# Reordering the attention and feed-forward steps: accumulators read ahead of the gate, a third chunk done early, weights in seven smaller staging parts

## The edit

- `read_acc`, ScalarE's copy of the three accumulators, stands ahead of the gate of its iteration, and the first `down` of a tile waits for one accumulator at a time, in place of all three.
- On VectorE the mask comes ahead of state, scan and scale in its iteration.
- A chunk begins at `4 * s - 6` and its x is split 8 iterations later, in place of `4 * s - 5` and 7: the same iteration for the x, one iteration earlier for the rest.
- Chunk 2's attention is done ahead of the first feed-forward iteration.
- Staging has seven parts of two blocks, in place of three of four; the loads and splits at the start are ordered anew.
- `y` has two slots, with a semaphore each, and each half of it is moved once it is read.

```diff
-HSLOT, GSLOT, STAGES = 3, 4, 3
-WCH = 4
+HSLOT, GSLOT, STAGES = 3, 4, 7
+WCH = 8
-X_AT = 7
+X_AT = 8
-    return 4 * s - 5
-BEGUN = {begins(s): s for s in range(2, CHUNKS)}
+    return 4 * s - 6
+BEGUN = {begins(s): s for s in range(3, CHUNKS)}
-        y = sb("y", [P, W])
+        y = sb("y", [P, 2, W])
# SyncE, move_y and the order of the loads
-                sp.wait_ge(y_ready, s + 1)
                 wait(sp, xlo_ready, s - 1)
                 for half in range(2):
+                    sp.wait_ge(y_ready, 2 * s + half + 1)
...
+            move_y(0)
             load_weights(0, 2)
-            move_y(0)
+            load_weights(0, 3)
+            move_y(1)
+            load_weights(0, 4)
+            load_weights(0, 5)
+            load_weights(1, 0)
+            move_y(2)
             load_chunk(3)
-            move_y(1)
             load_values(3)
-            load_weights(0, 3)
-            load_weights(1, 0)
             load_weights(1, 1)
+            load_weights(0, 6)
+            load_weights(1, 2)
+            load_weights(0, 7)
+            load_weights(1, 3)
             load_chunk(4)
-            move_y(2)
             load_values(4)
-            load_weights(1, 2)
+            load_weights(1, 4)
+            load_weights(1, 5)
             load_chunk(5)
             move_y(3)
             load_values(5)
-            load_weights(1, 3)
+            load_weights(1, 6)
+            load_weights(1, 7)
# TensorE, down and the start
-                if m == 0:
-                    wait(pe, res_ready, n * KD)
                 for c in range(KD):
+                    if m == 0 and n > 0:
+                        pe.wait_ge(res_ready, (n - 1) * KD + c + 1)
...
             att_values(1)
+            att_scores(2)
+            att_values(2)
# ScalarE
             for it in range(LAST):
                 n, m = divmod(it, MT)
+                if m == LAG and n > 0:
+                    read_acc(n - 1)
                 if n < N1:
                     gate(it)
                 else:
                     read_h(it)
                 if it > IT2:
                     split_g(it - 1)
-                if m == LAG and n > 0:
-                    read_acc(n - 1)
-                if (s := chunk_at(it, X_AT)) is not None:
-                    att_x(s)
...
-                if it < MPC:
-                    split_weights(0, 3 * MPC + it)
-                if n == 0:
-                    split_weights(1, m)
+                if it < 8:
+                    split_weights(0, 8 + it)
+                if 0 < it <= MT:
+                    split_weights(1, it - 1)
...
+                if it == 2:
+                    att_x(2)
+                if (s := chunk_at(it, X_AT)) is not None:
+                    att_x(s)
# VectorE, ahead of the loop
             att_mask(1)
-            for m in range(MPC):
+            att_scan(2)
+            att_decay(2)
+            att_scale(2)
+            att_state(1)
+            att_keep(2)
+            for m in range(2):
                 split_weights(0, m)
             att_x(0)
-            att_state(1)
-            for m in range(MPC, 2 * MPC):
+            att_mask(2)
+            for m in range(2, 4):
                 split_weights(0, m)
             att_x(1)
+            att_state(2)
+            for m in range(4, 8):
+                split_weights(0, m)
# VectorE, in the loop
-                if (s := chunk_at(it, X_AT)) is not None:
-                    att_x(s)
+                if (s := chunk_at(it, 3)) is not None:
+                    att_mask(s)
                 if (s := chunk_at(it, 5)) is not None:
                     att_state(s)
...
-                if (s := chunk_at(it, 3)) is not None:
-                    att_mask(s)
```

More of the change, by code:

```diff
@@ L136, in build @@
         mid_loaded = [sem(f"mid_loaded{i}") for i in range(2)]
-        mid_stored, out_stored, y_moved = sem("mid_stored"), sem("out_stored"), sem("y_moved")
+        mid_stored, out_stored = sem("mid_stored"), sem("out_stored")
+        y_moved = [sem(f"y_moved{i}") for i in range(2)]
         const_set, blank_set, ones_set = sem("const_set"), sem("blank_set"), sem("ones_set")
@@ L203, in move_y @@
             def move_y(s):
-                sp.wait_ge(y_ready, s + 1)
                 wait(sp, xlo_ready, s - 1)
                 for half in range(2):
+                    sp.wait_ge(y_ready, 2 * s + half + 1)
                     rows = slice(half * HP, half * HP + HD)
-                    sp.dma_start(x_new[half * HD:(half + 1) * HD, s % 2, :, :], y[rows, 0:KD * P]).then_inc(y_moved, Q)
+                    sp.dma_start(x_new[half * HD:(half + 1) * HD, s % 2, :, :],
+                                 y[rows, s % 2, 0:KD * P]).then_inc(y_moved[s % 2], Q)
                     to = 2 * HD + half * HD // 3
-                    sp.dma_start(x_new[to:to + HD // 3, s % 2, :, :], y[rows, KD * P:W]).then_inc(y_moved, Q)
+                    sp.dma_start(x_new[to:to + HD // 3, s % 2, :, :],
+                                 y[rows, s % 2, KD * P:W]).then_inc(y_moved[s % 2], Q)
             def load_weights(use, c):
@@ L304, in att_scores @@
                 pe.wait_ge(qq_ready, s + 1)
-                wait(pe, y_ready, before(s))
+                wait(pe, y_ready, 2 * before(s))
                 for p in range(PAIRS):
@@ L416, in att_y @@
             def att_y(s):
-                room = room_of(s)
+                room, slot = room_of(s), s % 2
                 act.wait_ge(y_done, s + 1)
-                wait(act, y_moved, s * MOVES * Q)
-                act.activation(room.pairs(y[0:HD, :]), room.a[0:HD, :, :], ACT.Copy)
-                act.activation(room.pairs(y[HP:HP + HD, :]), room.b[HP:HP + HD, :, :], ACT.Copy).then_inc(y_ready, 1)
+                wait(act, y_moved[slot], s // 2 * MOVES * Q)
+                for row, bank in ((0, room.a), (HP, room.b)):
+                    act.activation(room.pairs(y[row:row + HD, slot, :]), bank[row:row + HD, :, :],
+                                   ACT.Copy).then_inc(y_ready, 1)
             def att_x(s):
-                act.wait_ge(y_moved, (s + 1) * MOVES * Q)
+                act.wait_ge(y_moved[s % 2], (s // 2 + 1) * MOVES * Q)
                 wait(act, up_done, tiles_to_ring(s) * MT)
@@ L462, in _ @@
             att_y(0)
-            for m in range(MPC):
+            for m in range(4):
                 split_weights(0, m)
             att_kk_tok(1)
-            for m in range(MPC, 2 * MPC):
-                split_weights(0, m)
             att_y(1)
             att_x(0)
-            for m in range(2 * MPC, 3 * MPC):
+            att_kk_tok(2)
+            for m in range(4, 6):
                 split_weights(0, m)
             att_x(1)
+            att_y(2)
+            for m in range(6, 8):
+                split_weights(0, m)
             for it in range(LAST):
                 n, m = divmod(it, MT)
+                if m == LAG and n > 0:
+                    read_acc(n - 1)
                 if n < N1:
@@ L488, in _ @@
                     att_y(s)
-                if it < MPC:
-                    split_weights(0, 3 * MPC + it)
-                if n == 0:
-                    split_weights(1, m)
[L493 to L498, removed]
+                if it < 8:
+                    split_weights(0, 8 + it)
+                if 0 < it <= MT:
+                    split_weights(1, it - 1)
+                if IT2 - MT < it <= IT2:
+                    split_weights(2, (it - 1) % MT)
+                if IT2 < it <= IT2 + MT:
+                    split_weights(3, (it - 1) % MT)
+                if it == 2:
+                    att_x(2)
+                if (s := chunk_at(it, X_AT)) is not None:
+                    att_x(s)
             split_g(LAST - 1)
```

## The program it belongs to

```python
def _attn_ref(q, k, v, alpha):
    for t in range(S):
        state = alpha[:, :, t, :, None] * state + np.einsum('bhd,bhe->bhde', k[:, :, t], v[:, :, t])
        y[:, :, t] = np.einsum('bhd,bhde->bhe', q[:, :, t], state)
    return y
def _moe_ref(x, w_in, w_out):
    h = x @ w_in
    sp = np.where(h > 20.0, h, np.log1p(np.exp(np.minimum(h, 20.0))))
    return (h * np.tanh(sp)) @ w_out
def _moe2_ref(x, w_in, w_out):
    h = np.maximum(x @ w_in, 0.0)
    return h * h @ w_out
```

## Where the time went without the edit

| | |
|---|---|
| time, median of 3 runs | 957.54 us (956.13 to 958.26) |
| the profiled execution's own time | 952.22 us |
| its span | 950.5 us |
| TensorE (PE) busy | 903.0 us, 95% |
| VectorE (DVE) busy | 382.6 us, 40% |
| ScalarE (ACT) busy | 310.8 us, 33% |
| mean granted TensorE clock | 0.99 |
| PE share of the chain that ended last | 88% |

### Profiler output for the unedited kernel

How to read it: one execution, slowest core, us unless ns; L and a number is a source line. 1 busy time by engine, 2 the same in 40 slices (tenths; PEclk the granted TensorE clock), 3 DMA queues, 4 the chain that set the end, 5 groups by cost and what they waited for, 6 DMA issues and landing times.

```text
span 950.5 us, 13193 instructions
## 1 busy us (share of the span) xinstructions
PE 903.0 (95%) x5340; PEld 755.9 (80%) x5340; DVE 382.6 (40%) x669; ACT 310.8 (33%) x616; POOL 2.1 (0%) x11
## 2 busy tenths in 40 slices
PE   5888999999999999999989999899899899899898
PEld 5788988888888888888878788788788788788786
DVE  6655563344443344432223345333233243243222
ACT  4434333334233333332333433322322222222222
POOL 0000000000000000000000000000000000000000
PEclk9889999999999999999999999999999999999999
DMA  8422423110320311121132130010100100000000
GB/s 273 143 94 91 151 68 101 51 50 30 113 85 24 117 50 51 46 63 39 70 133 67 34 100 0 27 41 1 66 1 1 67 1 1 33 1 1 34 0 34
DMA packets 30988, 55.96 MB, mean 59 GB/s; under 512 B 3664, under 2 KB 16208, under 8 KB 30928
## 3 DMA queue, kind: packets, MB, share of 16 engines
q1 hardware_dynamic: 30928, 55.13, 17.8%
HBM read 40.96 MB, written 9.44 MB: 53 GB/s over the span
## 4 chain that ended last, share of the span: by engine, by line
PE 88%; ACT 3%; DMA 3%; issue 2%; DVE 2%; SPq 1%; ACTq 0%; DVEq 0%
PE acc_ps L372 40%; PE up_ps L354 13%; PE up_ps L356 13%; PE up_ps L355 13%; DMA stage<-w_out 2%; PE bank_a L308 2%; PE bank_a L331 2%; ACT res L457 2%; PE bank_a L325 2%; PE bank_t L313 1%; PE bank_t L339 1%; DVE score L549 1%; DMA x_new<-y 0%; SPq L212 0%; ACT g_hi L436 0%
## 5 line engine op out<-in xcount | busy, mean ns | idle before, releaser
L372 PE MATMUL acc_ps<-g_hi,wout_hi 128*128 128x512 f32 (+1 forms) x624 | 236.0, 378 | 20.1 <-ACT res L457 20.1
L354 PE MATMUL up_ps<-x_hi,win_hi 128*128 128x512 f32 (+1 forms) x624 | 236.2, 379 | 9.3 <-DVE x_lo L560 7.9
L355 PE MATMUL up_ps<-x_lo,win_hi 128*128 128x512 f32 (+1 forms) x624 | 233.6, 374 | 0.0
L356 PE MATMUL up_ps<-x_hi,win_lo 128*128 128x512 f32 (+1 forms) x624 | 233.5, 374 | 0.0
L372 PE MATMUL acc_ps<-g_hi,wout_lo 128*128 128x512 f32 (+1 forms) x624 | 233.0, 373 | 0.0
L372 PE MATMUL acc_ps<-g_lo,wout_hi 128*128 128x512 f32 (+1 forms) x624 | 233.0, 373 | 0.0
L572 DVE TENSOR_TENSOR g_lo<-h,g_hi 128x512 fp32r<-128x512 f32 (+1 forms) x208 | 133.7, 643 | 104.8 <-ACT g_hi L436 104.7
L566 DVE TENSOR_TENSOR h<-h 128x512 f32<-128x512 f32 x96 | 66.4, 692 | 260.5 <-ACT h L441 260.5
L434 ACT ACTIVATE h<-up_ps 128x512 f32<-128x512 f32 (+1 forms) x112 | 60.1, 537 | 285.6 <-PE up_ps L356 285.6
L372 PEld LDWEIGHTS acc_ps<-g_hi,wout_hi 128*128 128x128 f32 x624 | 117.8, 189 | 44.1 <-DVE g_lo L572 15.8
L441 ACT ACTIVATE h<-up_ps 128x512 f32<-128x512 f32 x96 | 57.4, 598 | 287.0 <-PE up_ps L356 287.0
(11 more groups left out here) (72 smaller groups left out, 576.7 us busy)
## 6 DMA issues: line engine op xcount, KB each, us to landing
att_in<-alpha SPq DMA_DIRECT2D x24, 258.5 KB, 3.0
att_in<-k SPq DMA_DIRECT2D x24, 256.0 KB, 4.0
att_in<-q SPq DMA_DIRECT2D x24, 256.0 KB, 4.2
stage<-w_in SPq DMA_DIRECT2D x8, 768.0 KB, 6.5
stage<-w_out SPq DMA_DIRECT2D x8, 768.0 KB, 4.9
att_in<-v SPq DMA_DIRECT2D x24, 192.0 KB, 2.6
att_in<-mid_dram SPq DMA_DIRECT2D x6, 768.0 KB, 6.0
mid_dram<-res SPq DMA_DIRECT2D x5, 768.0 KB, 5.2
```

The lines of the kernel that those rows point to most:

```text
L354: pe.matmul(bank, win_hi[:, c, w], x_hi[:, c, cols], start=(c == 0), stop=False)
L355: pe.matmul(bank, win_hi[:, c, w], x_lo[:, c, cols], start=False, stop=False)
L356: last = pe.matmul(bank, win_lo[:, c, w], x_hi[:, c, cols], start=False, stop=(c == KD - 1))
L372: last = pe.matmul(acc_ps[c][:, wide], a, b, start=(m == 0 and i == 0), stop=(m == MT - 1 and i == 2))
```

## Measured

Run time went down by 4.5%.

| | before | after |
|---|---|---|
| time, median | 956.84 us of 4 runs (952.53 to 958.26) | 912.29 us of 4 runs (911.76 to 914.22) |
| ratio | | 0.9545, 95% interval 0.9511 to 0.9579 |
| span of the profiled run | 950.5 us | 910.4 us |
| TensorE busy | 903.0 us | 896.3 us |
| TensorE idle (span less busy) | 47.5 us | 14.1 us |

The account below looks back on a forecast made before the run. TensorE was taken to bound the kernel almost everywhere, so only its idle time and clock could give time back. The terms 20 + 5 + 3 + 1 = 29 us took 957.5 to 928.5 us, range 920 to 938.

Parts of the forecast that it names:

- The reads: At a tile's end, the first down's ten waits for accumulator copies, 20.1 us in all, nearly all go: 20 us.
- The weights: In the first tile, smaller weight parts should shorten the waits for weights, where TensorE also idles: 1 us.
- The mask: The values' matmuls wait 7.0 us for it in six waits; putting it first in VectorE's iteration gives 5 us.
- Chunk 2 early: Its matmuls, at least 3.3 us, move into TensorE's 7.91 us idle before the first up: net 3 us.
- The two slots of y: At the start, they bring the second chunk's y forward, so the first up starts perhaps only 1 us later.
- The clock: In the slower case, gates hold TensorE for many short waits and pull its clock down; no separate size given.
- The way to end slower: At the start, chunk 2's loads and tighter weight loads stall ScalarE, and reads delay gates: about 962 us; slower chance 0.03.

## Looking back

### Why the prediction fell short

The change took the kernel from 956.8 to 912.3 us. The largest cause is the accumulator read: put alone on the kernel before, it measured 932.8 us against 955.4, 22.6 us less. The rest, 20.5 us, lies in the first 140 us. The prediction had 20 us for the read and 9 for the rest, and the 9 are what failed: it gave the waits for weights 1 us, and gave the attention's earlier begin nothing. The parts, added one on another:

| added | time | step | predicted |
|---|---|---|---|
| kernel before | 955.4 us | | |
| accumulator reads ahead of the gate | 932.8 us | 22.6 | 20 |
| weights: seven parts, order of loads, later splits | 925.3 us | 7.5 | 1 |
| attention one iteration earlier, mask ahead of the x split | 914.6 us | 10.7 | 5 |
| y in halves and two slots | 914.2 us | 0.4 | |
| chunk 2 ahead of the first tile | 912.3 us | 1.9 | 3 |

The steps hold for this order of adding; in another order the parts that act on the same waits would share them otherwise.

**The reads: right, by their mechanism.** The prediction said that the copies of the accumulators stood behind a gate's work and would run beside an up, and that nearly all of TensorE's 20.1 us of waits for them would go. All went. What it took too little is that a tile end costs more than its wait. With a wait of 2.75 us (612.63 to 615.38 us in the trace before) the nine matmuls behind it took 2.32 us, and without one 2.04 us: 2.75 + 0.28 = 3.03 us at each of the seven tile ends with a long wait, 21.2 us; the other three waits were 0.8 us together. That is 22.0 us, as the stretches show. The Trainium skill, "PSUM — Partial Sum Buffer", section "Engine vs sequencer instructions", says that ScalarE's, VectorE's and GpSimd's queues are strictly first in, first out. The traces agree: in the trace before the copies followed the 0.62 us copy of g_hi although the accumulators had been whole since 610.6 us.

**The weights: the step that failed most by ratio.** The prediction said "Smaller weight parts should shorten the waits for weights in the first tile, where TensorE also idles; I take 1 us". With the seven parts, the new order of the loads and the later splits added to the reads, the kernel took 925.3 us against 932.8, 7.5 us less. The price of 1 us was taken from no row. The wait did not stand in TensorE's list, where the gate's line is 1.4 us in all, but in ScalarE's, where four waits for w_out came to 18.0 us. Because ScalarE runs in order, each of them also held the gate of its iteration. The changed kernel has one, 3.1 us. The finer parts are only some of it: back at three large parts, with all else as changed, the kernel took 3.8 us more, and with w_out split one iteration sooner 3.3 us more. Another piece was no wait for weights at all: with the loads and splits reordered, the first gate started at 25.7 us in place of 28.9.

**The mask and the earlier begin: half seen.** The prediction took 5 us for the mask "first in VectorE's iteration". With only the x split put back ahead of the mask, in the mask's iteration, the kernel took 4.7 us more, so this figure was right. It missed that the attention one iteration earlier does a second thing. The moves of y are issued by the same in-order queue as the loads of w_out, and two of those loads stand behind them. In the trace before, the w_out load at 52.45 us follows chunk 2's y moves, and ScalarE goes on 6 us after it came for it. Begun an iteration earlier, the y moves and the load behind them came 2.3 us sooner (the load at 48.35 us in place of 50.60). Both together, added to the reads and the weights, measured 10.7 us, and ScalarE's waits for w_out fell from 7.6 to 2.6 us with them. That leaves 10.7 - 4.7 = 6.0 us for the earlier begin, which is a difference of steps and was not measured by a kernel of its own. The places agree: 4.6 us of this step lie behind the first tile, where only the mask's waits went, and 5.5 in it. Nor are the two apart there: without the earlier begin, TensorE's longest wait for a mask, 3.9 us, ended a line that began with ScalarE standing 5.9 us for w_out, the x split behind it and the mask behind that.

**Chunk 2 early: size about right.** With chunk 2's attention back in the loop and all else as changed the kernel took 1.9 us more; the prediction had 3. It was right that the gap of 7.9 us ahead of the first up would take chunk 2's matmuls. The changed kernel's first gate came 0.4 us sooner than in the kernel before (27.63 against 27.99 us), but with chunk 2 in the loop and the rest changed it came at 25.3 us. The filling delayed the first tile by 2.3 us, which the prediction put at 1. The two slots of y, which it named as the help at the start, brought 0.4 us, less than the runs' scatter.

**The clock: left out.** The granted clock in the first tile was 0.89 before and 0.99 after. The prediction had the clock only as a danger, in its case for slower. In the trace before, 11.4 us of the first tile ran at the lower level (26.0 to 30.6 and 61.4 to 68.2 us), after the change 0.5 us (to 26.5). TensorE was busy for 11.1 of the 11.4 us and 0.5 of the 0.5. An estimate from this: at half the clock at most half of the busy time is lost, so at most 5.3 of the 13.4 us gained there. No run changed the clock alone, so its share stays open below that. It is inside the steps above and no addition to them. The scatter of the kernel before points the same way: of seven further runs of it, the shortest took 952.6 us at a mean granted clock of 0.990 and the longest 958.9 us at 0.985.

**The way to end slower did not happen.** The prediction's 962 us, for which it gave no working, rested on two things: a ScalarE stalled by the tighter loads, and gates late by what the reads save. ScalarE's waits for w_out fell from 18.0 to 3.1 us, and reads ahead of the gate do not delay it: ScalarE idled 0.46 us between the last copy and the gate, since the up was still running.

### What to carry to other kernels

An in-order engine that splits, copies and gates makes every wait in its program a wait of the gate: list the waits of each such engine, and not only those of the bottleneck, and price the change from those rows. Read an accumulator ahead of the work that waits for the matmuls running now. When several small changes act on one start-up, each undone alone can show less than it brought: three large parts cost 3.8 us and splits one iteration sooner 3.3 here, but the weights' changes brought 7.5 and the earlier cadence 10.7 when they were added. Do both, and say in which order the parts were added. That the others cover for the one undone is the likely reason, and not shown by a run.

### What the runs showed of the hardware

Two things were not expected. The first is that a wait of TensorE costs more than its length, at the upper clock level: nine 512-column matmuls took 2.32 us right behind a wait and 2.04 us otherwise. The difference is in part how the chain is cut, from one matmul's end to the next one's: a matmul lasts 0.39 us and the next starts 0.23 us behind its start, so 0.16 us of overlap are lost at a wait. From start to start the nine took 2.15 us in place of 2.04. The chain two iterations ahead of the tile end in the trace before, and at it:

```profile
604.46 2.04 PE acc_ps L372 x9
...
615.38 2.32 PE acc_ps L372 x9
```

The second is a spell at the lower level of the clock (1.2 GHz) in the middle of the first tile before. The stretches around it, with the columns of the tables above:

```profile
58.00:59.50 1.50, 1.05 (x9) 1.05 (x9) 1.50 (x5) 1.50 (x6) 0.00 (x0) 1.00 0.32 117
59.50:61.00 1.50, 0.28 (x3) 0.07 (x1) 1.50 (x5) 1.50 (x5) 0.00 (x0) 1.00 0.00 0
61.00:62.50 1.50, 0.84 (x8) 0.87 (x10) 1.50 (x4) 0.21 (x1) 0.00 (x0) 0.62 0.00 0
62.50:64.00 1.50, 1.50 (x18) 1.14 (x16) 1.22 (x3) 0.00 (x0) 0.00 (x0) 0.50 0.00 0
64.00:66.00 2.00, 2.00 (x29) 1.98 (x26) 0.00 (x0) 0.47 (x1) 0.00 (x0) 0.50 0.00 0
66.00:68.00 2.00, 2.00 (x14) 1.91 (x13) 0.70 (x2) 1.23 (x3) 0.00 (x0) 0.50 0.06 15
68.00:70.00 2.00, 2.00 (x18) 2.00 (x18) 2.00 (x4) 0.45 (x2) 0.00 (x0) 0.95 0.22 56
```

Just before, ScalarE had stood 5.99 us at a w_out split; TensorE was idle 0.76 us, ran one up, and then idled 1.88 us for the mask, behind the x split. The grant fell to 0.50 and stayed there until 68 us although TensorE was busy again from about 61.7 us. After the change the waits that led up to the spell are gone, and from 26.5 us to the end of the first tile the clock is 1.00:

```profile
26.50:63.40 36.90, 34.66 (x324) 33.17 (x325) 28.08 (x60) 21.33 (x57) 0.00 (x0) 1.00 0.64 210
```

The other runs have such spells at long waits too. With three large parts TensorE waited 4.06 us until 35.0 us and the grant was at the lower level from 33.4 to 40.3; with w_out split an iteration sooner it waited 3.02 us until 38.2 and the spell was 37.8 to 41.3; with the reads and the weights alone it waited 3.94 us until 59.0 and the spell was 60.3 to 63.7. A wait need not bring one: the wait of 1.88 us until 79.8 us in the trace before had none, while with the reads alone one of 1.87 us until 81.9 had a spell from 82.6 to 86.0. None of the 0.84 us waits for the mask behind the first tile had one. So part of what a long wait costs is the spell that comes with it.
